# Linear attention and two MLP blocks on one core: another order for the end of the first batch, and attention visits one slot earlier in the second and third

**Profiler page.** How to read it: one execution, slowest core, us unless ns; L and a number is a source line. 1 busy time by engine, 2 the same in 40 slices (tenths; PEclk the granted TensorE clock), 3 DMA queues, 4 the chain that set the end, 5 groups by cost and what they waited for, 6 DMA issues and landing times.

```text
span 667.1 us, 15772 instructions
## 1 busy us (share of the span) xinstructions
PE 651.2 (98%) x6366; PEld 626.6 (94%) x6366; DVE 323.5 (48%) x539; ACT 261.3 (39%) x540; POOL 253.7 (38%) x253
## 2 busy tenths in 40 slices
PE   7879999999999999999999999999999999999998
PEld 4768999999999999999999999999999999999998
DVE  7847664236664246564232125665435543544522
ACT  5756444333444333544233334344314421432320
POOL 6776652114322113332112572346324631633220
PEclk7979999999999999999999999999999999999999
DMA  9674203006203007110013441130032014002101
GB/s 328 218 268 143 92 1 129 2 0 221 86 14 116 1 18 241 49 37 3 1 36 134 152 131 46 41 114 25 0 121 93 0 47 142 24 0 83 60 1 71
DMA packets 25017, 54.83 MB, mean 82 GB/s; under 512 B 2176, under 2 KB 16896, under 8 KB 24960
## 3 DMA queue, kind: packets, MB, share of 16 engines
q1 hardware_dynamic: 24960, 53.99, 23.7%
HBM read 44.55 MB, written 9.44 MB: 81 GB/s over the span
## 4 chain that ended last, share of the span: by engine, by line
PE 92%; DVE 3%; issue 2%; ACT 1%; DMA 1%; POOL 0%; SPq 0%; DVEq 0%; ACTq 0%; POOLq 0%
PE banks L761 23%; PE banks L791 22%; PE banks L1149 21%; PE banks L1221 6%; PE banks L1067 5%; PE banks L397 4%; PE banks L1124 2%; PE banks L458 2%; PE banks L523 2%; PE banks L515 2%; PE banks L709 1%; DMA qka_sb<-qka 1%; DVE tokiL L247 1%; PE banks L654 1%; PE banks L714 1%
## 5 line engine op out<-in xcount | busy, mean ns | idle before, releaser
L775 DVE SCALAR_TENSOR_TENSOR hidL<-banks,hidH 128x384 fp32r<-128x384 f32 x96 | 53.3, 556 | 121.2 <-ACT hidH L771 121.0
L761 PE MATMUL banks<-uH,w1H 128*128 128x384 f32 x288 | 100.0, 347 | 0.8 <-ACT uH L741 0.8
L791 PE MATMUL banks<-hidH,w2H 128*128 128x384 f32 x288 | 96.9, 336 | 1.5 <-ACT x_nat L635 0.7
L761 PE MATMUL banks<-uL,w1H 128*128 128x384 f32 x288 | 97.0, 337 | 1.2 <-DVE uL L746 0.7
L761 PE MATMUL banks<-uH,w1L 128*128 128x384 f32 x288 | 96.6, 335 | 0.0
L791 PE MATMUL banks<-hidH,w2L 128*128 128x384 f32 x288 | 96.5, 335 | 0.0
L791 PE MATMUL banks<-hidL,w2H 128*128 128x384 f32 x288 | 96.3, 334 | 0.0
L771 ACT ACTIVATE hidH<-banks 128x384 fp32r<-128x384 f32 x96 | 47.0, 490 | 92.1 <-PE banks L761 92.1
L1207 POOL TENSOR_TENSOR u2L<-x_res,u2H 128x384 fp32r<-128x384 f32 x24 | 24.4, 1016 | 95.8 <-ACT u2H L1201 95.8
L383 POOL TENSOR_TENSOR k_end<-qka_sb,tail 112x384 f32<-112x384 f32 x32 | 30.1, 941 | 74.6 <-DVE tail L346 71.6
L791 PEld LDWEIGHTS banks<-hidH,w2H 128*128 128x128 f32 x288 | 54.1, 188 | 3.4 <-issue 2.3
(11 more groups left out here) (131 smaller groups left out, 1408.2 us busy)
## 6 DMA issues: line engine op xcount, KB each, us to landing
qka_sb<-qka SPq DMA_DIRECT2D x29, 582.5 KB, 5.3
v_sb<-v_nat SPq DMA_DIRECT2D x32, 144.0 KB, 5.1
stage<-w SPq DMA_DIRECT2D x6, 768.0 KB, 5.8
x_dram<-u_t SPq DMA_DIRECT2D x8, 576.0 KB, 3.7
x_f<-x_dram SPq DMA_DIRECT2D x12, 384.0 KB, 4.5
x_res<-x_dram SPq DMA_DIRECT2D x8, 576.0 KB, 4.3
out_t<-stage SPq DMA_DIRECT2D x24, 192.0 KB, 1.9
stage<-tok_r_t SPq DMA_DIRECT2D x3, 768.0 KB, 4.4
```

What stands on the lines that cost most here:

```text
L761: last = nc.tensor.matmul(ps[:, 0:HALF], w[:, f, P * k:P * (k + 1)], x[half][:, k, :], start=(k == 0 and i == 0), stop=(k == DM_TILES - 1 ...
L775: nc.vector.scalar_tensor_tensor(hidL[s % 2][:], hid_ps[s % 2][:, 0:HALF], 0.0, hidH[s % 2][:].bitcast(F32), ALU.max, ALU.subtract).then_i ...
L791: last = nc.tensor.matmul(acc[m][:, 0:HALF], w[:, f, P * m:P * (m + 1)], x[s % 2][:], start=(f == 0 and i == 0), stop=(f == F_TILES - 1 an ...
```

**Timings so far.**

- median of three runs: 667.26 us
- the profiled execution: time, and its span: 668.97 us, 667.1 us
- TensorE (PE) busy: 651.2 us, 98% of the span
- VectorE (DVE), ScalarE (ACT), GpSimd (POOL) busy: 323.5, 261.3, 253.7 us
- PE busy in 0 to 15, 15 to 30, 30 to 45, 45 to 60 us: 10.75, 13.45, 12.16, 13.02 us
- granted PE clock in the same four stretches: 0.83, 0.95, 0.77, 1.00
- PE busy in 100 to 200 and 200 to 300 us: 99.66 us each
- PE's share of the chain of work that ended last: 92%

**Computes.**

```python
for t in range(S):                                    # gated linear attention
    state = alpha[:, :, t, :, None] * state + einsum('bhd,bhe->bhde', k[:, :, t], v[:, :, t])
    y[:, :, t] = einsum('bhd,bhde->bhe', q[:, :, t], state)
# first block, x = y with the heads side by side
xt = x.transpose(0, 2, 1)
u = x + (xt @ U @ V).transpose(0, 2, 1)
x = u + maximum(u @ w_ch1, 0) @ w_ch2
# second block
theta = x @ w_theta
y = einsum('ts,bsd->btd', w_tok_r, x * cos(theta)) + einsum('ts,bsd->btd', w_tok_i, x * sin(theta))
u = x + y
out = u + maximum(u @ w_ch, 0)
```

**Change tried.** It has five parts. In batch 0's attention, two calls of a product whose result nobody reads (`keep_warm`) follow the first scores; the loads of units 6 and 7 are asked for together and ahead of the second weight. The small residuals of V and U move from GpSimd to VectorE, ahead of the state scan of unit 6. GpSimd's weight parts 4 to 7 wait for the last two state scans. Behind the last unit the order of TensorE's, ScalarE's and VectorE's work is another: values and carried products of unit 7 come ahead of the second transposes, the token products ahead of the third transposes, and the hidden products of the first tile behind all low-rank products; some PSUM banks are others. In the MLPs of batches 1 and 2, nine of the ten visits move one slot ahead (slots 1, 3, ... 17, with the last still in slot 19), the low-rank slots go from 3, 5, 7 to 2, 4, 6, the state of unit 7 is copied to a contiguous tile as that of the others is, its scan comes behind the slot's `dve_hidden`, and the first two scans of the batch after next run in slots 20 and 21. VectorE's loop over batches is written out.

```diff
         def is_turned(b, u):
-            return not first_batch(b) and u < UNITS - 1
+            return not first_batch(b) and (u < UNITS - 1 or not first_batch(b - 1))
...
-        FIRST = 2
-        FIRST_LR1_SLOTS, LR1_SLOTS, LAST_LR1_SLOTS = (1, 3, 5), (3, 5, 7), (1, 2, 3)
+        FIRST_LR1_SLOTS, LR1_SLOTS, LAST_LR1_SLOTS = (1, 3, 5), (2, 4, 6), (1, 2, 3)
...
+        def first_visit(b):
+            return 2 if first_batch(b) else 1
+
+        def group_at(b, s):
             if s == G_SLOT - 1:
                 return GROUPS - 1
-            k, r = divmod(s - FIRST, 2)
+            k, r = divmod(s - first_visit(b), 2)
             return k if 0 <= k < GROUPS - 1 and r == 0 else None
 
-        EARLY_AT = (range(0, 0), range(0, 0), range(0, 1), range(1, 2), range(2, 3), range(3, 4), range(4, 7), range(7, 8))
-        AHEAD_HI = (range(8, 11), range(11, 13))
+        EARLY_HI = (range(0, 0), range(0, 0), range(0, 1), range(1, 2), range(2, 3), range(3, 4), range(4, 7), range(7, 8))
+        EARLY_LO = (range(0, 0), range(0, 0), range(0, 1), range(1, 2), range(2, 3), range(3, 3), range(3, 4), range(4, 8))
+        AHEAD_HI = (range(8, 10), range(10, 13))
...
-                if k == UNITS:
+                if k == UNITS and first_batch(b):
                     dve_state(dve, nxt, k - 1)
                 dve_hidden(dve, b, s)
-                if k is not None and 0 < k < UNITS:
+                if k is not None and 0 < k <= UNITS and not (k == UNITS and first_batch(b)):
                     dve_state(dve, nxt, k - 1)
...
                 if s == G_SLOT:
+                    if after is not None:
+                        dve_tail(dve, after, 0)
                     dve_g(dve, nxt)
                 if s >= LR_SLOT:
                     dve_lr(dve, nxt, 0, s - LR_SLOT)
+                if s == LR_SLOT and after is not None:
+                    dve_rel(dve, after, 0)
...
-        def pool_small_lo(pool):
-            pool.wait_ge(S["small_hi"], 5)
-            pool.wait_ge(S["q_rel_done"], UNITS)
+        def dve_small_lo(dve):
+            dve.wait_ge(S["small_hi"], 4)
...
-            sp.wait_ge(S["tail_done"], 5)
-            load_unit(sp, 0, 6)
-            load_v(sp, 0, 6)
             sp.wait_ge(S["rel_done"], 5)
+            for u in range(6, UNITS):
+                load_unit(sp, 0, u)
+                load_v(sp, 0, u)
+            sp.wait_ge(S["tail_done"], 7)
             load_weight(sp, 1)
...
-                if u == UNITS - 3:
-                    pool_small_lo(pool)
-                for i in EARLY_AT[u]:
+                if u >= UNITS - 2:
+                    pool.wait_ge(S["st_done"], u + 1)
+                for i in EARLY_LO[u]:
                     part_lo(pool, i)
...
+            act_output(act, 0, UNITS - 1)
             act_lr_x(act, 0, 0, 1)
-            act_output(act, 0, UNITS - 1)
...
                 if u == UNITS - 2:
                     nc.vector.memset(g_sb[3 * RANK:P, :].bitcast(F32), 0.0).then_inc(S["setup_dve"], 1)
+                    dve_small_lo(dve)
                 dve_state(dve, 0, u)
...
             pe_scores(pe, 0, 0).then_inc(S["scores_ready"], 1)
+            keep_warm(2 * KEEP_WARM)
             pe_state(pe, 0, 0)
...
             lr_turn(pe, 0, 0, 0).then_inc(S["first_turned"], 1)
-            pe.wait_ge(S["updates_done"], updates_before(0, UNITS - 1))
-            pe.wait_ge(S["mask_done"], UNITS - 1)
+            pe_values(pe, 0, UNITS - 1).then_inc(S["half_done"], 1)
+            pe_carried(pe, 0, UNITS - 1).then_inc(S["y_ready"], 1)
+            pe.wait_ge(S["updates_done"], updates_before(0, UNITS))
+            pe.wait_ge(S["mask_done"], UNITS)
             lr_turn(pe, 0, 0, 1).then_inc(S["first_turned"], 1)
-            pe_values(pe, 0, UNITS - 1).then_inc(S["half_done"], 1)
-            pe.wait_ge(S["x_t_done"], 1)
-            lr_turn(pe, 0, 0, 2).then_inc(S["first_turned"], 1)
-            pe.wait_ge(S["x_t_done"], 2)
-            first_g(pe, UNITS - 2)
-            pe_carried(pe, 0, UNITS - 1).then_inc(S["y_ready"], 1)
             pe.wait_ge(S["setup_dve"], SETUP_DVE + 1)
             pe.wait_ge(S["small_lo"], 1)
             pe.wait_ge(S["early_g_done"], 1)
             lr_product(pe, 0, 0, 0)
-            pe.wait_ge(S["updates_done"], updates_before(0, UNITS))
+            first_g(pe, UNITS - 2)
+            first_g(pe, UNITS - 1).then_inc(S["g_ready"], 1)
+            pe.wait_ge(S["x_t_done"], 1)
+            lr_turn(pe, 0, 0, 2).then_inc(S["first_turned"], 1)
             lr_product(pe, 0, 0, 1)
-            first_g(pe, UNITS - 1).then_inc(S["g_ready"], 1)
-            hidden_products(pe, 0, 0, range(DM_TILES - 1))
             pe.wait_ge(S["g_done"], 1)
             lr_product(pe, 0, 0, 2)
+            hidden_products(pe, 0, 0, range(DM_TILES - 1))
             hidden_products(pe, 0, 1, range(DM_TILES - 1))
```

More of the change, by code:

```diff
@@ L491, in is_turned, with turned_before @@
         def is_turned(b, u):
-            return not first_batch(b) and u < UNITS - 1
+            return not first_batch(b) and (u < UNITS - 1 or not first_batch(b - 1))
+        def turned_before(b):
+            return UNITS * (b - 1) - (1 if b > 1 else 0)
         def act_turn(act, b, u):
@@ L550, in group_ready @@
                 if is_turned(b, k - 2):
-                    pe.wait_ge(S["st_turned"], (UNITS - 1) * (b - 1) + k - 1)
+                    pe.wait_ge(S["st_turned"], turned_before(b) + k - 1)
                 else:
@@ L556, in group_ready @@
                 pe.wait_ge(S["y_done"], n - 2)
-            made = sum(s < FIRST + 2 * k for s in slots_of_lr1(b - 1, b))
+            made = sum(s < first_visit(b - 1) + 2 * k for s in slots_of_lr1(b - 1, b))
             if k <= LR_HALF:
@@ L646, in g_bank @@
         def g_bank(pair):
-            return bank[7] if PAIR_DIM * pair < EARLY_G else bank[1]
+            return bank[7] if PAIR_DIM * pair < EARLY_G else bank[2]
         def first_g(pe, u):
@@ L689, in lr_banks @@
             if first_batch(b) and half == 0:
-                return ((bank[6], bank[0]), (bank[1], bank[2]), (bank[6], bank[7]))[m]
+                return ((bank[6], bank[0]), (bank[1], bank[5]), (bank[6], bank[7]))[m]
             return bank[0], bank[1]
@@ L821, in mixer_kernel @@
         AHEAD = 2
-        def group_at(s):
+        def first_visit(b):
+            return 2 if first_batch(b) else 1
+        def group_at(b, s):
             if s == G_SLOT - 1:
                 return GROUPS - 1
-            k, r = divmod(s - FIRST, 2)
+            k, r = divmod(s - first_visit(b), 2)
             return k if 0 <= k < GROUPS - 1 and r == 0 else None
-        EARLY_AT = (range(0, 0), range(0, 0), range(0, 1), range(1, 2), range(2, 3), range(3, 4), range(4, 7), range(7, 8))
-        AHEAD_HI = (range(8, 11), range(11, 13))
+        EARLY_HI = (range(0, 0), range(0, 0), range(0, 1), range(1, 2), range(2, 3), range(3, 4), range(4, 7), range(7, 8))
+        EARLY_LO = (range(0, 0), range(0, 0), range(0, 1), range(1, 2), range(2, 3), range(3, 3), range(3, 4), range(4, 8))
+        AHEAD_HI = (range(8, 10), range(10, 13))
         SLOT_HI = {s: (2 * s + 13, 2 * s + 14) for s in range(5)} | {5: (23,)}
-        AHEAD_LO, FIRST_LO = range(8, 11), range(11, 13)
+        AHEAD_LO, FIRST_LO = range(8, 10), range(10, 13)
         QUERY_LO = (range(13, 14), range(15, 16), range(17, 19), range(20, 22))
@@ L847, in mlp_batch_pe @@
             for s in range(SLOTS):
-                k = group_at(s) if nxt is not None else None
+                k = group_at(b, s) if nxt is not None else None
                 pe_hidden(pe, b, s)
-                fills = nxt is not None and s < FIRST
+                fills = nxt is not None and s < first_visit(b)
                 if s in lr1_slots and fills:
@@ L856, in mlp_batch_pe @@
                     if nxt is not None:
-                        banks_left(pe, nxt, (s - FIRST) // 2)
+                        banks_left(pe, nxt, (s - first_visit(b)) // 2)
                     pe_lr(pe, b, 1, lr1_slots.index(s))
@@ L875, in mlp_batch_act @@
             for s in range(SLOTS):
-                k = group_at(s - 1) if nxt is not None else None
-                u = group_at(s) if nxt is not None else None
+                k = group_at(b, s - 1) if nxt is not None else None
+                u = group_at(b, s) if nxt is not None else None
                 if k is not None:
@@ L915, in mlp_batch_act, with mlp_batch_dve @@
                     act_lr_hi(act, nxt, 0, s - LR_SLOT)
-        def mlp_batch_dve(dve, b, nxt):
+        def mlp_batch_dve(dve, b, nxt, after):
             lr1_slots = slots_of_lr1(b, nxt)
             for s in range(SLOTS):
-                k = group_at(s - 1) if nxt is not None else None
+                k = group_at(b, s - 1) if nxt is not None else None
                 if k is not None and k < UNITS:
                     dve_mask(dve, nxt, k)
-                if k == UNITS:
+                if k == UNITS and first_batch(b):
```

(35 more changed lines are left out.)

**Forecast.** TensorE was taken to pace the MLP; VectorE's scans, a clock below full and, at its end, chained small steps bound batch 0's attention. Terms -0.5, -2.6 and -0.8 sum to -3.9, kept as -3.5: 663.8 us, range 660.9 to 666.3.

**After the run.** Run time stayed within half a per cent, down by 0.35%.

In 17 runs beside 17 of the kernel before, the changed kernel took 664.66 us (median; 663.15 to 666.74) against 666.76. The ratio is 0.9965, with a 95% interval of 0.9955 to 0.9975: 2.3 us faster, 1.7 to 3.0. On another chip, with 12 runs, it was 664.21 against 667.68 us, ratio 0.9956 (0.9939 to 0.9973).

The account below looks back on a forecast made before the run.

Parts of the forecast that it names:

- Warm-up products at the start: Start of batch 0's attention: two products fill TensorE's idle gap, and an earlier clock rise removes most of a 0.64 us wait; -0.5.
- Small residuals off GpSimd: End of batch 0's attention: on VectorE they fit roughly into 1.29 us of idle time, and what follows comes some 0.9 earlier.
- The new order behind the last unit: End of batch 0's attention: unit 7's carried products first, last low-rank product from 47.09 to about 44; -2.6 with the residuals' 0.9.
- The MLPs of batches 1 and 2: Earlier visits remove the x_nat wait, 0.2 us a batch; copied state cuts 24 carried products from 0.87 to about 0.64; -0.8.
- The outcome that was feared: First MLP slots: GpSimd's four held-back weight residuals come late, costing more than is saved, 668.8 us; slower by over 0.2%: 0.05.

**Why the prediction was right in direction and too large.**

The measured outcome, 2.3 us faster (1.7 to 3.0), and 2.9 us on a second chip, has two causes of similar size, as far as the intervals tell. **The first is the MLP part**: with it alone the kernel took 666.13 us against 667.86 (1.9 us faster, 0.9 to 2.9), and in traces it takes 0.71 to 0.76 us off each of two MLPs, 1.43 together where it stood alone. **The second is that GpSimd no longer works beside the last two state scans of batch 0** (the small residuals moved to VectorE, the weight parts held back). With those two put back, the kernel was only 1.1 us faster than the one before (from 2.3 faster to 0.3 slower), where the changed kernel was 2.9 faster on the same chip (1.8 to 4.1). With all parts of the first batch and without the MLP part it took 665.96 us (2.0 faster, 1.2 to 2.8); 1.9 and 2.0 are more than the 2.3 and 2.9 measured together, but the intervals allow for it. Between two traces with the same old order behind the last unit, one with GpSimd's work as before and one as changed, the way from unit 7's scan to batch 1's MLP shrinks from 109.89 to 107.93 us, and the two scans lie 3.33 instead of 3.88 us apart.

The forecast was -3.5 us, trimmed from a sum of -3.9. Its terms:

- *Warm-up products at the start, -0.5: wrong.* Without them the kernel took 664.03 us, with them 664.21. They do lift the granted clock of 7.5 to 15 us from 0.77 to 1.00, but the third state scan comes at 17.82 us either way: VectorE's own work sets the pace. The 0.64 us wait that the term rested on stood in one trace, whose granted clock from 7.5 to 15 us was 0.65; no other trace has it at that place.
- *Small residuals off GpSimd, -0.9: right in mechanism, too small (about 1.8, together with the weight parts held back, one of which waits for the scan of unit 6 and four for that of unit 7).* The scan of unit 6 fell from 2.22 to 0.95 us, the last one from 1.59 to 0.96. What was missing is the follow-up: the stretched scan leaves TensorE without work for 1.55 to 1.62 us before unit 7's update products, and in all three traces where that happens the granted clock of 37.5 to 45 us is lower, 0.54 to 0.81; it is 1.00 in all six where it doesn't. That the idle time causes the lower clock is read from nine traces, and was not varied by itself. The run times point to the clock too: with both put back nine of twelve runs had a mean granted clock of 0.992 or less, against three of twelve runs of the changed kernel, and at 0.992 the two kernels' mean spans were nearly the same, 665.43 us (six runs) and 665.1 (three). The Trainium skill's page "SBUF — State Buffer", section "SBUF: two separate sides", says that VectorE with two SBUF inputs and a GpSimd operation that reads SBUF lock their shared port for a whole instruction, so that the later one waits. The trace agrees: in the kernel before GpSimd's operation began at 32.70 and ended at 34.57; the scan, recorded from 33.16 on, ended at 35.38, 0.81 us after it, and alone it takes 0.93.
- *The new order behind the last unit, -1.7: this is the term that failed.* Of unit 7's carried products the forecast said: "Put first, they bring the last low-rank product, now at 47.09, to about 44": it came at 41.91, sooner still. But that gain was taken for the kernel's, and it ends some 11 us later at another engine. With the old order put back alone the kernel took 664.08 us, against 664.21 with the new one. In the traces the new order starts the first down products 1.29 us sooner, and then TensorE stands 1.40 us in the first MLP's slot 2 until GpSimd, behind its weight parts, has batch 1's first queries at 53.09; with the old order they are ready at 53.15. From unit 7's scan to batch 1's MLP the new order is worth 0.17 to 0.19 us (107.93 against 107.76 and 107.74). The forecast had said that GpSimd's weight splits would "eat some of it"; they ate nearly all.
- *The MLPs of batches 1 and 2 (no more wait for x_nat, and shorter carried products), -0.8: right, and mis-sized.* It was 1.43 in the traces. The copied state gave what was forecast (24 carried products 0.87 to 0.65 us). The wait for x_nat was taken as 0.2 us from the list of waits, which counts only time in which TensorE is idle by its modelled ends; in the chain of before the down products around it took 0.46 us longer (from 224.69, where the hidden products end, to 226.71, or 2.02 us, against 1.56).

One cost was in no term. With the new order of loads TensorE stops for 1.25 us within the scores of unit 5, where it waits for no semaphore, until 1.5 us after a packet of its instruction queue has landed. With the loads put back alone the packet comes sooner and the stop is gone, batch 1's MLP starts 1.20 us sooner in the trace, and the kernel took 663.17 us against 664.21 (the intervals overlap). So the change most likely gives part of its gain back there.

That the time fell well within the stated range is partly luck. Two terms of 2.2 us together (warm-ups, new order) earned about 0.2, the other two, 1.7 together, earned about 3.2, and a cost of some 1 us wasn't foreseen.

The outcome that was feared, 668.8 us because weight parts held back come too late for the first MLP slots, didn't occur as a loss; but the same list of GpSimd's is what limits the gain.

**What to carry to other kernels.**

When a chain of small steps is shortened, follow it to the next point where another engine's list joins it: here a gain of 1.3 us lasted about 5 us of time, up to the first use of what GpSimd makes behind its splits. Keep GpSimd's SBUF operations away from the one VectorE operation that others wait for, and count the clock with it, for the idle time that a stretched scan leaves was followed by a stretch at a lower clock in all three traces that have it. Look at the instruction queue when an engine stops among instructions that wait for nothing: the order of data loads can go with when its packets come. Don't size a term by one trace where the clock differs between runs; a second trace of unchanged code, which any partial experiment gives, shows how much is the run.

**What the runs showed of the hardware.**

The mean granted clock of a run goes roughly with its span, for one and the same kernel. Of 29 runs of the kernel before in one series, the eleven at 0.992 had a mean span of 665.98 us and the four at 0.997 one of 664.35; two at 0.990 had 667.65. The order isn't strict: seven at 0.995 had 666.47. For the changed kernel on that chip it was 665.1 us at 0.992 (three runs) and 661.48 at 1.000 (four). In the traces the slow stretches lie in the first 45 us, among the small products. Most of them follow a stop of TensorE, but a stop alone doesn't decide: with the same stop of 1.25 us near 25 us the granted clock of 22.5 to 37.5 us was 0.87 and then 0.91 in one trace of the changed kernel, and 1.00 in the other; with a stop of 2.67 us it was 0.75 and then 0.57.

TensorE can stop in the midst of products that wait for no semaphore, and the traces tie these stops to its instructions. In all six traces with the new order of loads it stops once between 24 and 27 us, for 0.26 to 2.67 us; in five of them after the 20th of 24 score products, and in the kernel without the two warm-up calls, which stand ahead in its list, four products later. It goes on 1.29 to 1.50 us after a 16 KB packet of the queue `q8 instruction` has landed. Eleven more stops inside groups of products, in seven traces between 20 and 36 us, end 1.13 to 1.52 us after such a landing; in the changed kernel the three stops lie 126 and 251 products apart. With the old order of loads the packet landed at 23.45 us instead of 24.35 to 25.79, and no stop is there. The Trainium skill's page "Runtime: NRT & Kernel Launch", section "Instruction fetch mechanics", says that an engine's sequencer fetches its instructions by a DMA queue of its own, block by block, mostly hidden. The traces agree with the blocks, and show a fetch that isn't hidden: it costs up to 2.67 us here. What made the packets late was not varied by itself, and that `q8` is TensorE's queue is taken from the times alone.
